# Routing search in six digits with none for the last expert, weight low parts on VectorE, gated product in PSUM

### Which function is being tuned?

```python
for idx in np.argsort(-(x @ w_gate).flatten()):
    tok, e = int(idx) // E, int(idx) % E
    if assigned[tok] >= 0 or counts[e] >= cap:      # cap = N // E = 384
        continue
    assigned[tok] = e
    counts[e] += 1
for e in range(E):
    mask = assigned == e
    out[mask] = np.maximum(x[mask] @ w1[e], 0.0) @ w2[e]
...
gate = 1.0 / (1.0 + np.exp(-(x2 @ w_gate2)))        # x2 is the out of above, F2 = 1536
y = (gate * (x2 @ w_val)) @ w_out
```

### What was edited?

The search goes from 7 passes to 6, with digits of 6, 6, 5, 5, 5 and 5 bits; the first two compare with 63 levels. The counting matmuls load 128 columns of weights (8 that count and 120 that follow in the array) in place of 8, and the count goes to all 128 partitions. The last expert takes the tokens that are left, with no search, so the loop is one round shorter and the last but one expert is written out. The low parts of the expert weights move from GpSimd to VectorE (in gated steps 5 to 10). The product of gate and value is written to the value's PSUM bank and not to SBUF, so the value block of step f waits for the low part of the product of step f-2, and the sigmoid waits for the product only. The comparison with the first digit's levels of the next search is tied to slot NPASS + 9 and thus moves from gated step 11 to step 10.

```diff
-    NB = 32
-    SHIFTS = [27, 22, 17, 12, 7, 2, 0]
+    NB = 64
+    SHIFTS = [26, 20, 15, 10, 5, 0]
     NPASS = len(SHIFTS)
-
-
-    LEVELS = [slice(1, NB)] * (NPASS - 1) + [slice(0, 4)]
+    LEVELS = [slice(1, 64)] * 2 + [slice(1, 32)] * (NPASS - 3) + [slice(0, 32)]
...
+        def remaining(r):
+
+            link(r, dve.tensor_tensor(tied[:, :], still_open[:, :], e_rank[:, :], ALU.mult))
+            link(r, dve.tensor_reduce(first[:, :], tied[:, :], AX.X, ALU.max))
+            dve.tensor_scalar(e_idx[:, :], first[:, :], -1.0, float(E), ALU.mult, ALU.add).then_inc(e_ready, 1)
+            link(r, dve.memset(cand[:, NT:], 0.0))
+            link(r, dve.tensor_reduce(cand[:, 0:NT], prefs, AX.X, ALU.max))
+            dve.tensor_scalar(away[:, :], cand[:, :], -4096.0, 4096.0, ALU.mult, ALU.add).then_inc(cand_ready, 1)
...
-            dve.tensor_tensor(prod[:, s, :], prod[:, s, :], ps[2 * s + 1][:, 0:CAP], ALU.mult).then_inc(prod_ready, 1)
+            dve.tensor_tensor(ps[2 * s + 1][:, 0:CAP], prod[:, s, :], ps[2 * s + 1][:, 0:CAP], ALU.mult).then_inc(prod_ready, 1)
...
                     if n == NPASS:
-                        members(r)
+                        members(r) if more is True else remaining(r)
...
-                    if n in (NPASS + 6, NPASS + 7):
+                    if more is True and n in (NPASS + 6, NPASS + 7):
                         choose(r + 1, n - NPASS - 6)
-                    if n == NPASS + 9:
+                    if more is True and n == NPASS + 9:
                         thresholds(r + 1, 0)
...
                 late(n)
                 n += 1
+                if more and 5 <= f < 5 + n_expert:
+                    split_lo(dve, r, f - 5)
                 product(p, f)
...
             if f >= 2:
-                act.wait_ge(p_lo_ready, M2 * p + f - 1)
+                act.wait_ge(prod_ready, M2 * p + f - 1)
...
             if more:
-                need(pool, scattered, 16 * TT * p)
-                for n in range(2):
-                    split_lo(pool, p + 1, n)
                 gather(p + 1)
-                for n in range(2, n_expert):
-                    split_lo(pool, p + 1, n)
             scatter(p)
...
-                ins = pe.matmul(psR[0:E, LEVELS[n]], pref[:, t, :], above[:, t, LEVELS[n]], start=(t == 0), stop=(t == NT - 1))
+                ins = pe.matmul(psR[:, LEVELS[n]], pref_cols[:, t * E:t * E + P], above[:, t, LEVELS[n]], start=(t == 0),
+                                stop=(t == NT - 1))
...
-                need(pe, prod_ready, M2 * p - (1 if m < 2 else 0))
+                need(pe, p_lo_ready, M2 * p - (1 if m < 2 else 0))
...
             if f >= 2:
-                pe.wait_ge(prod_ready, M2 * p + f - 1)
+                pe.wait_ge((sig_ready, p_lo_ready)[g], M2 * p + f - 1)
...
-        with pe.Fori(1, E - 1) as p:
+        with pe.Fori(1, E - 2) as p:
             expert(p, True)
+        expert(E - 2, "last")
         expert(E - 1, False)
```

More of the change, by code:

```diff
@@ L567, in experts @@
     XW = 3 * P
-    NB = 32
-    SHIFTS = [27, 22, 17, 12, 7, 2, 0]
+    NB = 64
+    SHIFTS = [26, 20, 15, 10, 5, 0]
     NPASS = len(SHIFTS)
-    LEVELS = [slice(1, NB)] * (NPASS - 1) + [slice(0, 4)]
+    LEVELS = [slice(1, 64)] * 2 + [slice(1, 32)] * (NPASS - 3) + [slice(0, 32)]
+    SPREAD, CAND_SUM, CAND_BELOW = 64, 128, 192
     ident, ones_bf, low_neg, iota_row, ids = (const[n] for n in ("ident", "ones_bf", "low_neg", "iota_row", "ids"))
@@ L595, in experts @@
     top = kept("top", [P, NT], F32)
-    pref = kept("pref", [P, NT, E], BF16)
+    pref = kept("pref", [P, NT + P // E, E], BF16)
+    prefs = pref[:, 0:NT, :]
+    pref_cols = pref[:, :, :].rearrange("p t e -> p (t e)")
+    still_open = kept("still_open", [P, E], F32)
     base = kept("base", [P, 1], I32)
@@ L601, in experts @@
     theta = kept("theta", [P, NB], I32)
-    full = kept("full", [E, NB], BF16)
-    n_full = kept("n_full", [E, 1], BF16)
+    full = kept("full", [P, NB], BF16)
+    n_full = kept("n_full", [P, 1], BF16)
     digit = kept("digit", [P, 1], I32)
@@ L783, in threshold_table @@
         dve.tensor_copy(act8[:, :, :], e_rank[:, :].unsqueeze(1).to_broadcast([P, NT, E])).then_inc(act_set, 1)
+        dve.memset(still_open[:, :], 1.0).then_inc(act_set, 1)
+        dve.memset(pref[:, NT:, :], 0.0).then_inc(act_set, 1)
         dve.wait_ge(tabled, NPASS + 2)
-        dve.wait_ge(act_set, 1)
+        dve.wait_ge(act_set, 3)
     def vector(dve, finished):
@@ L811, in choose @@
                 link(r, dve.tensor_scalar(top[:, :], top[:, :], 0.5, None, ALU.max))
-                dve.tensor_tensor(pref[:, :, :], sel[:, :, :], top[:, :].unsqueeze(2).to_broadcast([P, NT, E]),
+                dve.tensor_tensor(prefs, sel[:, :, :], top[:, :].unsqueeze(2).to_broadcast([P, NT, E]),
                                   ALU.is_equal).then_inc(pref_ready, 1)
@@ L834, in count_full @@
             dve.wait_ge(count_done, r * NPASS + n + 1)
-            dve.tensor_scalar(full[:, LEVELS[n]], psR[0:E, LEVELS[n]], CAP - 0.5, None, ALU.is_ge, ALU.add,
+            dve.tensor_scalar(full[:, LEVELS[n]], psR[:, LEVELS[n]], CAP - 0.5, None, ALU.is_ge, ALU.add,
                               accum_out=n_full[:, :]).then_inc(n_full_ready, 1)
@@ L841, in descend @@
             if n == NPASS - 1:
-                link(r, dve.tensor_reduce(most[:, :], psR[:, NB:NB + E], AX.X, ALU.max))
+                link(r, dve.tensor_reduce(most[:, :], psR[:, SPREAD:SPREAD + E], AX.X, ALU.max))
                 link(r, dve.tensor_scalar(digit[:, :], most[:, :], -1.0, None, ALU.add))
             else:
-                link(r, dve.tensor_reduce(digit[:, :], psR[:, NB:NB + E], AX.X, ALU.max))
+                link(r, dve.tensor_reduce(digit[:, :], psR[:, SPREAD:SPREAD + E], AX.X, ALU.max))
             link(r, dve.scalar_tensor_tensor(base[:, :], digit[:, :], SHIFTS[n], base[:, :], ALU.logical_shift_left,
@@ L856, in members @@
             tau = theta[:, 0:1].bitcast(F32)
-            link(r, dve.scalar_tensor_tensor(tied[:, :], psR[:, NB:NB + E], most[:, 0:1], e_rank[:, :], ALU.is_equal,
+            link(r, dve.scalar_tensor_tensor(tied[:, :], psR[:, SPREAD:SPREAD + E], most[:, 0:1], e_rank[:, :], ALU.is_equal,
                                              ALU.mult))
@@ L861, in members @@
             link(r, dve.tensor_scalar(closing[:, :], e_rank[:, :], first[:, 0:1], None, ALU.is_equal))
+            step(dve.tensor_tensor(still_open[:, :], still_open[:, :], closing[:, :], ALU.subtract))
             close = closing[:, :].unsqueeze(1).to_broadcast([P, NT, E])
-            link(r, dve.tensor_tensor(sel[:, :, :], pref[:, :, :], close, ALU.mult))
+            link(r, dve.tensor_tensor(sel[:, :, :], prefs, close, ALU.mult))
             link(r, dve.tensor_reduce(chooser[:, :], sel[:, :, :], AX.X, ALU.max))
@@ L874, in slots @@
             dve.wait_ge(rank_done, r + 1)
-            step(dve.tensor_tensor_scan(upto[:, :], zeros[:, 0:2 * NT], psR[:, 64:64 + 2 * NT], 0.0, ALU.add, ALU.add))
-            link(r, dve.tensor_tensor(away[:, :], away[:, :], psR[:, 128:128 + 2 * NT], ALU.add))
+            step(dve.tensor_tensor_scan(upto[:, :], zeros[:, 0:2 * NT], psR[:, CAND_SUM:CAND_SUM + 2 * NT], 0.0, ALU.add, ALU.add))
+            link(r, dve.tensor_tensor(away[:, :], away[:, :], psR[:, CAND_BELOW:CAND_BELOW + 2 * NT], ALU.add))
             link(r, dve.tensor_tensor(rank[:, :], upto[:, :], away[:, :], ALU.add))
@@ L932, in product_part @@
             dve.wait_ge(p_hi_ready, M2 * p + f + 1)
-            dve.tensor_tensor(h_lo[:, s, :], prod[:, f % 2, :], h_hi[:, s, :].bitcast(F32),
+            dve.tensor_tensor(h_lo[:, s, :], ps[2 * (f % 2) + 1][:, 0:CAP], h_hi[:, s, :].bitcast(F32),
                               ALU.subtract).then_inc(p_lo_ready, 1)
@@ L940, in early @@
             def early(n):
-                if more and 0 < n <= NPASS:
+                if more is True and 0 < n <= NPASS:
                     count_full(r, n - 1)
@@ L945, in late @@
                 if more:
-                    if 0 < n <= NPASS:
+                    if more is True and 0 < n <= NPASS:
                         descend(r, n - 1)
-                    if 0 < n < NPASS:
+                    if more is True and 0 < n < NPASS:
                         thresholds(r, n)
                     if n == NPASS:
-                        members(r)
+                        members(r) if more is True else remaining(r)
                     if n == NPASS + 1:
@@ L1003, in vector @@
         token_ids(0)
+        for n in range(3):
+            split_lo(dve, 0, n)
         choose(1, 0)
         choose(1, 1)
-        split_lo(dve, 0, 2)
         for a in range(3):
             x_part(0, a)
+        split_lo(dve, 0, 3)
         thresholds(1, 0)
@@ L1011, in vector @@
             h_part(0, m)
+            split_lo(dve, 0, 4 + m)
         expert(0, True)
-        with dve.Fori(1, E - 1) as p:
+        with dve.Fori(1, E - 2) as p:
             expert(p, True)
```

(29 more changed lines are left out.)

### Where does the old version spend its time?

How to read it: one execution, slowest core, us unless ns; L and a number is a source line. 1 busy time by engine, 2 the same in 40 slices (tenths; PEclk the granted TensorE clock), 3 DMA queues, 4 the chain that set the end, 5 groups by cost and what they waited for, 6 DMA issues and landing times.

```text
span 933.0 us, 18741 instructions
## 1 busy us (share of the span) xinstructions
PE 840.4 (90%) x6886; PEld 788.7 (85%) x6886; DVE 550.3 (59%) x1408; ACT 297.0 (32%) x554; POOL 246.4 (26%) x202
## 2 busy tenths in 40 slices
PE   3999999811799999999999999999999999999995
PEld 2998998811689898989999898989899988999995
DVE  6677776787347645664665575456646754764221
ACT  4545555321323421432243123213321341233221
POOL 4333434253302510431062016103410520152001
PEclk9999999955799999999999999999999999999998
DMA  8999999132202300310130023003201300130000
GB/s 115 147 158 154 162 158 166 49 110 81 81 1 69 93 22 6 115 43 21 45 115 21 0 61 99 21 0 104 56 21 45 100 24 12 45 115 22 1 1 21
DMA packets 135455, 62.59 MB, mean 67 GB/s; under 512 B 115120, under 2 KB 128688, under 8 KB 135408
## 3 DMA queue, kind: packets, MB, share of 16 engines
q1 hardware_dynamic: 132720, 53.31, 27.2%
q0 software_dynamic: 2688, 8.65, 2.5%
HBM read 52.90 MB, written 9.04 MB: 66 GB/s over the span
## 4 chain that ended last, share of the span: by engine, by line
PE 61%; DVE 21%; issue 6%; ACT 5%; SPq 3%; DMA 2%; POOL 1%; ACTq 0%; DVEq 0%; POOLq 0%
PE ps L1197 26%; PE ps L1219 12%; PE psOut L1242 6%; PE psR L1157 4%; DVE shared L898 4%; PE psI L465 3%; DVE prod L928 3%; DVE h_lo L933 2%; PE psT L436 2%; PE psS L454 2%; DVE sel L806 2%; ACT h_hi L1049 2%; PE psJ L471 2%; ACT W L717 1%; PE psX L497 1%
## 5 line engine op out<-in xcount | busy, mean ns | idle before, releaser
L1197 PE MATMUL ps<-x_hi,Wgv 128*128 128x384 f32 x960 | 267.9, 344 | 0.1
L727 POOL TENSOR_TENSOR W<-raw,W 128x1152 fp32r<-128x1152 f32 (+3 forms) x47 | 115.6, 2460 | 397.8 <-ACT W L717 396.7
L1197 PE MATMUL ps<-x_lo,Wgv 128*128 128x384 f32 x576 | 193.8, 336 | 0.0
L1197 PEld LDWEIGHTS ps<-x_hi,Wgv 128*128 128x128 f32 x960 | 174.7, 188 | 1.6 <-DVE x_lo L921 0.5
L1242 PE MATMUL psOut<-Wo,h_hi 128*128 128x320 f32 x576 | 128.7, 310 | 0.0
L1049 ACT ACTIVATE h_hi<-prod 128x384 fp32r<-128x384 f32 x96 | 50.5, 526 | 240.8 <-DVE prod L928 240.8
L933 DVE TENSOR_TENSOR h_lo<-prod,h_hi 128x384 fp32r<-128x384 f32 x96 | 86.5, 901 | 41.1 <-ACT h_hi L1049 41.1
L1219 PE MATMUL ps<-h_hi,W 128*128 128x384 f32 x384 | 109.6, 348 | 0.0
L1197 PEld LDWEIGHTS ps<-x_lo,Wgv 128*128 128x128 f32 x576 | 108.4, 188 | 0.0
L1242 PEld LDWEIGHTS psOut<-Wo,h_hi 128*128 128x128 f32 x576 | 99.2, 188 | 0.0
L1197 PE MATMUL ps<-x_hi,W 128*128 128x384 f32 x320 | 90.2, 347 | 0.5 <-DVE x_lo L912 0.5
(11 more groups left out here) (173 smaller groups left out, 1294.5 us busy)
## 6 DMA issues: line engine op xcount, KB each, us to landing
raw<-in_moe_w_dram SPq DMA_DIRECT2D x16, 512.0 KB, 4.0
raw<-in_moe_w_dram SPq DMA_DIRECT2D x16, 480.0 KB, 3.6
raw<-in_moe_w_dram SPq DMA_DIRECT2D x16, 256.0 KB, 3.8
q_raw<-in_q_dram SPq DMA_DIRECT2D x24, 160.0 KB, 3.3
k_raw<-in_k_dram SPq DMA_DIRECT2D x24, 160.0 KB, 4.0
v_aug<-in_v_dram SPq DMA_DIRECT2D x24, 160.0 KB, 4.3
o_raw<-in_o_gate_dram SPq DMA_DIRECT2D x24, 160.0 KB, 4.4
x_dram<-x_sb SPq DMA_DIRECT2D x24, 160.0 KB, 3.0
```

The lines of the kernel that those rows point to most:

```text
L727: eng.tensor_tensor(lo, src, hi.bitcast(F32), ALU.subtract).then_inc(wt_lo, 1)
L1197: ins = pe.matmul(out_ap, parts(w, cols), x[:, a, :], start=(k == 0), stop=(k == len(passes) - 1))
```

### How long did it take before?

| what | before |
| --- | --- |
| median of 3 runs, us | 934.62 (934.04 to 938.77) |
| the profiled execution: its own time, us | 934.74 |
| span of the profiled execution, us | 933.0 |
| TensorE matmul busy | 840.4 us, 90% |
| VectorE busy | 550.3 us, 59% |
| GpSimd busy | 246.4 us, 26% |
| one expert of the loop (334.0 to 424.5 us): TensorE busy | 87.96 of 90.50 us |
| small counting matmuls L1157 | 1344 |

### What happened to the run time?

Run time went down by 4.3%.

The kernel takes 895.07 us (median of 4 runs, 893.91 to 896.24) against 934.33 us before; the ratio is 0.9573, with a 95% interval of 0.955 to 0.9596.

A forecast was written before the change was run, and what follows sets the result against it. TensorE was taken to bound the kernel from the first expert on; 5.9 + 6.9 + 11 + 3.5 - 9.6 - 2 = 15.7 us less gave about 919 us, range 908 to 928 us.

The forecast's parts named there:

- the price of the shape: Count matmuls in TensorE's stream: loading weights of 128 columns should cost TensorE about the same; no gain was forecast.
- One pass less for six experts: Search matmuls in TensorE's stream: one pass less saves 0.98 us in each of six experts, 5.9 us.
- No search for the last expert: Search matmuls for the last expert: seven passes of 0.98 us fall away, 6.9 us.
- The waits of the transposes vanish: TensorE's transposes waiting for x_lo, 13.9 us: nearly vanish as the weight subtractions leave GpSimd, a gain of 11 us.
- VectorE pays 7 us per expert and gets back 6 to 10: VectorE: the weight subtractions cost it about 7 us per expert, but it gets back 6 to 10.
- The first compare of the next search: Gated step 10: it doubles to 2 us ahead of the product; the next expert's first block waits, costing 9.6 us.
- wider second compare: Second search pass: the wider compare may hold its count 0.3 us in seven, a cost of 2 us.
- The start: Start of the kernel: the gather no longer stands behind GpSimd's subtraction and the search is shorter, 3.5 us gained.

### Why was the prediction right in its direction and wrong in its size?

**The main cause of the measured outcome** is what happened to the search for the next expert's tokens within TensorE's own stream: less of it, in a cheaper shape, and with its helpers on VectorE at better times. With the two other parts of the change undone (low parts of the weights back on GpSimd, gated product back in SBUF) the kernel took 890.13 us. So the search side alone takes 44 us off the 934: in that kernel's trace, within the experts, the cheaper shape gives 9.9 us, the smaller number of small matmuls 11.7 us, and waits for VectorE that are gone 19.7 us. The two other parts together give 5 us of that back: the product in PSUM costs 8.0 us, and the weights on VectorE gain 3.0 us where the product is in SBUF.

**The step that failed** is the price of the shape. It was put at nothing without a row to show it, and it is the largest term of the sum that was missing.

- **"Weights of 128 columns should cost TensorE about the same."** They cost less. With the whole array used for the counts and spreads in the kernel before, and nothing else changed, the kernel took 920.75 us and its span lost 14.1 us (ratio 0.9825, 0.9791 to 0.9858); with the narrow form (8 columns, or 8 rows) put back alone, the changed kernel took 904.61 us, 9.5 us more. That is 0.14 to 0.15 us for each count and each spread between ordinary matmuls. A narrow matmul starts 0.27 us after the ordinary one before it, a whole-array one 0.18 us, and the next ordinary one starts later too. The Trainium skill (TensorEngine Tiling (Array Packing), Key Properties) says that a change of the tiling mode drains TensorE. The later start is in line with it, but no row shows in which mode the narrow matmul runs, so why the shape costs stays open.
- **One pass less for six experts, 5.9 us.** The removed pass is worth that, but the two wider digits give part of it back. In the narrow form of both kernels, the counts and spreads of one expert add 6.87 us to TensorE's stream with 7 passes and 6.14 us with 6 (each priced by the step between the ordinary matmuls around it, less 0.17). For six experts that is 4.4 us.
- **No search for the last expert, 6.9 us.** Right by the same measure: 6.87 us. The stage in which the last expert is routed fell by more, from 85.12 to 74.63 us: 5.1 us are the eleven counts and spreads that stood in it, 3.1 the waits named next, about 1 the place of the mark, and 1.2 are not assigned.
- **The waits of the transposes vanish, 11 us, because VectorE no longer runs against GpSimd.** All 13.9 us went, and the steps around them shrank by 16.9 us, but the cause was wrong; that the number was near was luck. With the subtractions back on GpSimd the waits stayed away (0.3 us); with the product back in SBUF as well they stayed away too (0.6 us). With 7 passes and nothing but the choice of the best expert moved one gated step earlier, they fell from 13.9 to 4.9 us. In the kernel before, that choice stood ahead of the product and met GpSimd there (2457 ns for a compare that takes 357). One pass less moved every helper of the search up by one slot. What took the last 4.3 us was not isolated: the other helpers moved too, and with an earlier gather GpSimd's own subtractions start earlier.
- **A wait that the forecast left out.** The matmuls that make the token ids waited 0.5 us per expert for their one-hot rows. That wait is gone, also with the subtractions back on GpSimd: one of the instructions that make these rows took up to 3156 ns before, and none takes more than 959 ns in the changed kernel. With the choice alone moved it stayed, so it hangs on another slot.
- **VectorE pays 7 us per expert and gets back 6 to 10.** It got back near 6, and none of it mattered. The subtractions add 6.8 us to VectorE's busy time per expert where nothing is stretched (42.62 to 49.38 us, product in PSUM) and only 1.2 us where their move also ends the stretching (47.96 to 49.19 us, product in SBUF). The low part of the product fell from 949 to 555 ns, but TensorE does not wait for it within a step: with the product in SBUF, an expert takes 80.73 us where the subtractions are on GpSimd and the low part takes 870 ns, and 80.58 us where they are on VectorE and it takes 556 ns.
- **The first compare of the next search, now in step 10 and 63 levels wide, holds the next expert's first block: 9.6 us.** The mechanism was right and the size too large: the wait is 6.7 us, 1.1 us in each of six experts. The compare waits for the last transposes and takes 1.80 us, and a subtraction of 0.95 us stands between it and the product:

```profile
314.42 1.80 DVE L835 TENSOR_TENSOR shared<-best,thr_tab 128x756 bf16<-128x756 f32 x2 [2.46 <-PE psR L1205]
316.14 0.95 DVE L732 TENSOR_TENSOR W<-raw,W 128x768 fp32r<-128x768 f32 x1
317.01 0.55 DVE L945 TENSOR_TENSOR ps<-prod,ps 128x384 f32<-128x384 f32 x1
```

With the product in SBUF the wait is 0, with the subtractions on GpSimd 1.5 us. The 2 us for the wider second compare do not show in any row of waits.
- **The start, 3.5 us.** Right: 4.0 us, of which the wait for the first gather gives 3.0. With the subtractions back on GpSimd that wait was 12.3 us again. The start is good to about 2 us only: with nothing but the product put back in SBUF, the first mark came 1.8 us later (254.85 for 253.09).

The table sums the steps of TensorE's stream between the first and the eighth mark, before and after, each from the start of one matmul to the start of the next; the start of the program stands apart. Three of the small blocks lie ahead of the first mark in both kernels, so the first two rows are 0.5 and 0.4 us different from what the bullets give.

| term | forecast, us | measured, us |
| --- | --- | --- |
| shape of counts and spreads (69 places) | 0 | 9.9 |
| fewer of them: a pass less, and none for the last expert | 12.8 | 11.7 |
| transposes no longer wait | 11 | 16.9 |
| token id matmuls no longer wait | 0 | 4.5 |
| first block of the next expert waits | -9.6 | -7.7 |
| wider second compare | -2 | not seen |
| first rank matmul after the search starts later | 0 | -1.8 |
| all other steps of the experts | 0 | 3.2 |
| start | 3.5 | 4.0 |
| sum | 15.7 | 40.7 of 40.9 |

Of the 25 us between forecast and measurement, the shape is 10, the transposes 6 (their waits were longer than the idle time alone, and 11 of 13.9 us were forecast), the token ids 4.5, and two costs that were set too high 4. The 3.2 us of the other steps have no cause shown.

### What carries over to other kernels?

When TensorE bounds a kernel, price a small matmul by the gap that it opens in the stream, from the last ordinary matmul before it to the first after it, and not by its own length; here 8 columns or rows cost 0.14 to 0.15 us more than the whole array. Relief for an engine that nothing waits for is worth nothing by itself: ask which instruction stands ahead of the one that is waited for, because moving that one by a slot may do most of the work (here 9.0 of 13.9 us). A buffer that is kept in PSUM until its last reader is done ties TensorE's next block to that reader; here that cost 8.0 us with the subtractions ahead of the reader on VectorE, and 2.6 us without them.

### What did the runs show of the hardware that was not expected?

- A block of matmuls with 8 columns, or one with 8 rows, between ordinary ones costs 0.14 to 0.15 us more on average than the same work in whole-array form. Around the same 31 levels the step is 0.95 and 0.79 us, around the spread 0.38 and 0.21 us.
- 24 counts of 63 levels in whole-array form open a gap of 0.89 us, 24 counts of 31 levels one of 0.79 us: twice the levels for 0.10 us.
- VectorE's instructions with both inputs in SBUF could be stretched while GpSimd subtracted (the low part of the product to 949 ns, a compare to 2457 ns); the product, with one input in PSUM, took 552 ns in the same kernel. With GpSimd subtracting in both kernels, the low part of the product took 870 ns with the product in SBUF and 555 ns with it in PSUM. The Trainium skill (SBUF — State Buffer, Who interferes with whom) says that a VectorE instruction with two SBUF inputs contends with a GpSimd instruction that reads SBUF. The two runs agree.
